# Gated products of two token chunks as seven half-size products in place of eight, with the first chunk's combined product moved ahead of them

## The edit

gated(1) and gated(2) become eight rounds gated(u) over 768 tokens at once. In each round w1 and w2, side by side, with each of the two split in halves of 256 rows, and the two chunks of x, with the same halves of rows, form 2 x 2 blocks of a matrix product, which is made by seven products of two slices each, instead of eight. Four of the seven need sums of weight blocks and three or four sums of columns of x. The column sums are made once; the weight sums are made in every round from w1 and w2, which are read again from HBM into three rotating buffers (two of them the staging tiles): GpSimd makes four sums and one rest, ScalarE the high part. VectorE puts the seven results together from PSUM. The chunk 0 combined product runs ahead of the rounds, and the first weights of the expert stage are loaded after the last round's product g3. The orders of the attention stage's pieces and loads on all engines are also changed in many small places (its functions are the same).

```diff
...
+        acc_r = over("acc", TT * 512, f32r)
+        stage_r = [over(f"stage{s}", 1024, f32r) for s in range(2)]
+        def x_half(t, j, n):
+            if n == 1:
+                return t[:, 2 * j * T:2 * (j + 1) * T].rearrange("p (c t) -> p c t", c=2)[:, :, S:S + NC]
+            return t[:, 2 * j * T:2 * (j + 1) * T].rearrange("p (c b s) -> p c b s", c=2, b=2)[:, :, :, NC:S]
+        def as_half(t, n):
+            return t.rearrange("p (c t) -> p c t", c=2) if n == 1 else \
+                t.rearrange("p (c b s) -> p c b s", c=2, b=2)
+        def g_place(t, d):
+            return t[:, d * T + NC:(d + 1) * T]
+        GT1 = [x_half(t, 0, 2) for t in xt]
+        GT1_32 = x_half(xt32, 0, 2)
+        GT2, GT3 = [[g_place(acc_r, d + x) for x in range(2)] for d in (0, 2)]
+        GT4 = [ahead_r[:, x * 2 * NC:(x + 1) * 2 * NC] for x in range(2)]
+        GT2_32, GT3_32, GT4_32 = g_place(acc, 1), g_place(acc, 3), ahead[:, 2 * NC:]
+        G_X11, G_X12, G_X22, G_X21 = GT2_32, g_place(acc, 0), GT3_32, GT4_32
+        g_raw = [w32[3][:, 0:1024], stage[0][:, :], stage[1][:, :]]
+        g_lo = [wb[1][:, 0:1024], stage_r[0][:, :], stage_r[1][:, :]]
+        g_hi = [wb[0][:, i * 1024:(i + 1) * 1024] for i in range(2)]
+        def g_s(u, i):
+            return [[t[:, i * 256 + c * P:i * 256 + (c + 1) * P] for c in range(2)] for t in (g_hi[u % 2], g_lo[u % 3])]
+        gu3 = [w32[3][:, 1024 + i * NC:1024 + (i + 1) * NC] for i in range(2)]
+        gu2 = [q_sb[:, 0:NC], k_sb[:, 0:NC]]
+        gc21 = v_sb[:, 0:NC]
+        def g_bank(u, i):
+            return 4 * ((u + 1) % 2) + i
...
+            def load_raw(u):
+                b = u % 3
+                if u == 0:
+                    sp.wait_ge(b0_done, FT)
+                elif u < 3:
+                    sp.wait_ge(ab_lo, (0, 6, 8)[u])
+                else:
+                    sp.wait_ge(g3_done, u - 2)
+                for i, w in enumerate((moe_w1, moe_w2)):
+                    sp.dma_start(g_raw[b][:, i * 512:(i + 1) * 512].rearrange("p (c n) -> p c n", c=CT),
+                                 w[:, u * P:(u + 1) * P].rearrange("(c p) n -> p c n", p=P)).then_inc(ld_raw[b], 16)
+            for u in range(FT):
+                load_raw(u)
+            sp.wait_ge(g3_done, FT)
...
-                    pool.wait_ge(b_done, N_LATE)
+                    pool.wait_ge(g3_done, FT)
+                    pool.wait_ge(ab2_made, FT)
...
+            def gated_sums():
+                pool.wait_ge(u_done, 2 * STEPS)
+                pool.wait_ge(x_hi, STEPS)
+                pool.wait_ge(x_lo, STEPS)
+                both_parts(G_X12, 0, 2, x12_made)
+                both_parts(G_X11, 0, 1, x11_made)
+                pool.wait_ge(x12_made, 1)
+                pool.wait_ge(x11_made, 1)
+                pool.tensor_tensor(GT1_32, as_half(G_X12, 2), as_half(G_X11, 2), ALU.subtract).then_inc(gt_sums, 1)
+                pool.wait_ge(x22_made, 1)
+                pool.wait_ge(gt_sums, 1)
+                pool.tensor_tensor(as_half(GT2_32, 2), as_half(G_X22, 2), GT1_32, ALU.subtract).then_inc(gt_sums, 1)
+            def gated_s(u):
+                raw = g_raw[u % 3]
+                a11, a12, a21, a22 = [raw[:, i * 256:(i + 1) * 256] for i in range(4)]
+                pool.wait_ge(ld_raw[u % 3], 32 * (u // 3 + 1))
+                pool.tensor_tensor(a22, a21, a22, ALU.add).then_inc(gs_sums, 1)
+                pool.tensor_tensor(a21, a11, a21, ALU.subtract).then_inc(gs_sums, 1)
+                pool.wait_ge(gs_sums, 4 * u + 2)
+                pool.tensor_tensor(a11, a22, a11, ALU.subtract).then_inc(gs_sums, 1)
+                pool.wait_ge(gs_sums, 4 * u + 3)
+                pool.tensor_tensor(a12, a12, a11, ALU.subtract).then_inc(gs_sums, 1)
+            def gated_s_lo(u):
...
+                pool.wait_ge(gs_hi, u + 1)
+                pool.tensor_tensor(g_lo[u % 3], g_raw[u % 3], f(g_hi[u % 2]), ALU.subtract).then_inc(gs_lo, 1)
+            gated_sums()
+            gated_s(0)
+            gated_s_lo(0)
+            gated_s(1)
+            gated_s_lo(1)
+            gated_s(2)
+            for u in range(2, FT):
+                gated_s_lo(u)
+                if u + 1 < FT:
+                    gated_s(u + 1)
...
+            def gated_s_hi(u):
+                act.wait_ge(gs_sums, 4 * (u + 1))
+                if u < 2:
+                    act.wait_ge(b0_done, FT)
+                else:
+                    act.wait_ge(g3_done, u - 1)
+                copy(g_hi[u % 2], g_raw[u % 3]).then_inc(gs_hi, 1)
+            def gated_copy(u):
+                act.wait_ge(g1_done, u + 1)
+                if u >= 2:
+                    act.wait_ge(ab2_made, u - 1)
+                copy(gu3[u % 2], ps[:, g_bank(u, 0), 0:NC]).then_inc(g1_copied, 1)
+            def ab1_part(u):
+                act.wait_ge(ab1_made, u + 1)
+                copy(abT[1][0][:, u * NC:(u + 1) * NC], gc21).then_inc(ab1_hi, 1)
+            def ab2_part(u):
+                act.wait_ge(ab2_made, u + 1)
+                copy(abT[0][0][:, u * NC:(u + 1) * NC], gu2[u % 2]).then_inc(ab2_hi, 1)
...
+            def gated_raw():
+                dve.wait_ge(u_done, 2 * STEPS)
+                dve.wait_ge(x_hi, STEPS)
+                dve.wait_ge(x_lo, STEPS)
+                both_parts(G_X22, 1, 2, x22_made)
+                dve.wait_ge(ab_lo, AHEAD)
+                both_parts(G_X21, 1, 1, x21_made)
+                dve.wait_ge(gt_sums, 2)
+                dve.tensor_tensor(GT3_32, G_X22, G_X12, ALU.subtract).then_inc(gt3_made, 1)
+                dve.wait_ge(x21_made, 1)
+                dve.tensor_tensor(GT4_32, GT2_32, G_X21, ALU.subtract).then_inc(gt4_made, 1)
+            def gated_t_lo(i):
+                dve.wait_ge(gt_hi, i + 1)
+                if i == 0:
+                    dve.wait_ge(gt_sums, 2)
+                elif i == 1:
+                    dve.wait_ge(gt4_made, 1)
+                t, t32 = ((GT1, GT1_32), (GT2, GT2_32), (GT3, GT3_32), (GT4, GT4_32))[i]
+                rest(t[1], t32, t[0]).then_inc(gt_lo, 1)
+            def second_sum(u):
+                dve.wait_ge(g6_done, u + 1)
+                dve.wait_ge(g1_copied, u + 1)
+                if u >= 2:
+                    dve.wait_ge(ab2_lo, u - 1)
+                dve.tensor_tensor(gu2[u % 2], ps[:, g_bank(u, 1), 0:NC], gu3[u % 2], ALU.add).then_inc(gu2_made, 1)
+            def ab1_rest(u):
+                dve.wait_ge(ab1_hi, u + 1)
+                w = slice(u * NC, (u + 1) * NC)
+                rest(abT[1][1][:, w], gc21, abT[1][0][:, w]).then_inc(ab1_lo, 1)
+            def ab2_product(u):
+                dve.wait_ge(g3_done, u + 1)
+                dve.wait_ge(gu2_made, u + 1)
+                dve.tensor_tensor(gu2[u % 2], ps[:, g_bank(u, 2), 0:NC], gu2[u % 2], ALU.add).then_inc(gc12_made, 1)
+                dve.wait_ge(gc12_made, u + 1)
+                dve.wait_ge(gc22_made, u + 1)
+                dve.tensor_tensor(gu2[u % 2], gu2[u % 2], gu3[u % 2], ALU.mult).then_inc(ab2_made, 1)
+            def ab2_rest(u):
+                dve.wait_ge(ab2_hi, u + 1)
+                w = slice(u * NC, (u + 1) * NC)
+                rest(abT[0][1][:, w], gu2[u % 2], abT[0][0][:, w]).then_inc(ab2_lo, 1)
+            def ab1_product(u):
+                dve.wait_ge(g7_done, u + 1)
+                dve.tensor_tensor(gu3[u % 2], ps[:, g_bank(u, 1), 0:NC], gu3[u % 2], ALU.add).then_inc(gu3_made, 1)
+                dve.wait_ge(g4_done, u + 1)
+                dve.wait_ge(gu3_made, u + 1)
+                if u:
+                    dve.wait_ge(ab1_lo, u)
+                dve.scalar_tensor_tensor(gc21, ps[:, g_bank(u, 3), 0:NC], -1.0, gu3[u % 2], ALU.mult, ALU.add)\
+                    .then_inc(gc21_made, 1)
...
+                dve.wait_ge(g5_done, u + 1)
+                dve.tensor_tensor(gu3[u % 2], ps[:, g_bank(u, 2), 0:NC], gu3[u % 2], ALU.add).then_inc(gc22_made, 1)
+                dve.wait_ge(g2_done, u + 1)
+                dve.wait_ge(gc21_made, u + 1)
+                dve.tensor_tensor(gc21, ps[:, g_bank(u, 0), 0:NC], gc21, ALU.mult).then_inc(ab1_made, 1)
...
-            def gated(t):
-                for i in range(FT * t, FT * t + FT):
-                    ff, late = i % FT, i - AHEAD
-                    for w, bank, done, free in ((wa, 2 * (i % 2), a_done, a_copied), (wb, 2 * (i % 2) + 1, b_done, ab_made)):
-                        if late >= 2:
-                            pe.wait_ge(free, late - 1)
-                        else:
-                            pe.wait_ge(ab0_made, FT - (2, 1, 0, 0)[bank])
-                        for c in range(CT):
-                            for x, y in PASSES:
-                                m = pe.matmul(as_chunk(ps[:, bank, 0:NC], t), w[x][:, c * F + ff * P:c * F + (ff + 1) * P],
-                                              chunk(xt[y][:, c * T:(c + 1) * T], t),
-                                              start=c == 0 and (x, y) == PASSES[0],
```

(225 more changed lines are left out.)

276 lines of the change are left out of this document (142 added, 134 removed).

## The computation

```python
def _attn_ref(q, k, v, M_prev, z_prev, beta):      # B, H, S, D = 2, 8, 576, 64
    local = softmax(causal(q @ k.T / 8)) @ v
    mem_out = (phi(q) @ M_prev) / (phi(q) . z_prev + 1e-6)
    g = sigmoid(beta)
    return g * mem_out + (1 - g) * local

def _moe_ref(x, w1, w2, w3, w_out):                # x [1152, 512], w1, w2 [512, 1024]
    a = x @ w1
    b = x @ w2
    h = a * b @ w3
    return h @ w_out                               # [1152, 512]

def _moe2_ref(x, domain_probs, w1, w2):            # 4 experts
    out = 0
    for e in range(E):
        h = np.maximum(x @ w1[e], 0.0)
        out += p[:, e:e + 1] * (h @ w2[e])
    return out
```

## Where the time went without the edit

| | us |
|---|---|
| median of 3 runs | 714.8 (714.3 to 714.81) |
| profiled execution, its own time | 714.39 |
| its span | 712.6 |
| busy: PE / DVE / ACT / POOL | 699.0 / 390.5 / 273.6 / 244.2 |
| PE busy in 217 to 334 us | all but 0.02 |
| granted TensorE clock, mean | 0.998 |

### Profiler output for the unedited kernel

The page is one execution under the profiler, slowest core; times in us unless marked ns, Lnnn a source line. Parts: engine busy times, 40 slices in busy tenths (PEclk is TensorE's granted clock), DMA queues, the critical chain, the costliest instruction groups (busy, mean ns, idle before and its releaser), DMA issues.

```text
span 712.6 us, 11141 instructions
## 1 busy us (share of the span) xinstructions
PE 699.0 (98%) x4294; PEld 634.9 (89%) x4294; DVE 390.5 (55%) x707; ACT 273.6 (38%) x609; POOL 244.2 (34%) x276
## 2 busy tenths in 40 slices
PE   7999999999999999999999999999999999999998
PEld 6788887788999999999989989899898898998986
DVE  4667777785645212276755756346754366661532
ACT  4656666776634212245422324112432034240210
POOL 3656588876740000154540334102322004340000
PEclk9999999999999999999999999999999999999999
DMA  6552334412001000011210032100122001111002
GB/s 166 153 155 69 76 86 107 120 36 56 19 1 60 1 1 1 0 60 60 60 60 1 0 109 68 59 0 0 59 90 87 0 0 59 66 53 44 15 0 74
DMA packets 44340, 37.99 MB, mean 53 GB/s; under 512 B 32912, under 2 KB 33936, under 8 KB 44304
## 3 DMA queue, kind: packets, MB, share of 16 engines
q1 hardware_dynamic: 42672, 36.18, 17.1%
q10 hardware_dynamic: 1632, 1.34, 0.6%
HBM read 35.15 MB, written 2.36 MB: 53 GB/s over the span
## 4 chain that ended last, share of the span: by engine, by line
PE 92%; DMA 3%; DVE 1%; SPq 1%; ACT 1%; POOL 1%; issue 0%; POOLq 0%
PE ps L1621 28%; PE ps L1582 25%; PE ps L1548 9%; PE ps L1563 7%; PE ps L1351 5%; PE ps L1361 4%; PE ps L1470 3%; PE ps L1443 3%; PE ps L1417 3%; PE ps L1301 1%; PE ps L1458 1%; PE ps L1426 1%; DMA beta_sb<-in_beta_dram 1%; PE ps L1339 1%; PE ps L1421 1%; DMA wa_lo_too<-in_moe_w_dram 1%
## 5 line engine op out<-in xcount | busy, mean ns | idle before, releaser
L1621 PE MATMUL ps<-ht_lo,ht_hi 128*128 128x512 f32 x288 | 112.2, 390 | 0.0
L1621 PE MATMUL ps<-ht_hi,ht_lo 128*128 128x512 f32 x288 | 112.2, 390 | 0.0
L1621 PE MATMUL ps<-ht_hi 128*128 128x512 f32 x288 | 112.0, 389 | 0.0
L734 POOL TENSOR_TENSOR wb_hi_too<-stage 128x512 f32<-128x512 f32 x8 | 10.4, 1299 | 243.2 <-PE ps L1582 124.7
L781 ACT ACTIVATE ht_lo_too<-ps 128x256 f32<-128x256 f32 (+1 forms) x32 | 13.2, 412 | 135.6 <-PE ps L1582 135.6
L1621 PEld LDWEIGHTS ps<-ht_hi 128*128 128x128 f32 x288 | 54.1, 188 | 11.4
L1621 PEld LDWEIGHTS ps<-ht_hi,ht_lo 128*128 128x128 f32 x288 | 54.1, 188 | 10.8
L1621 PEld LDWEIGHTS ps<-ht_lo,ht_hi 128*128 128x128 f32 x288 | 54.1, 188 | 10.6
L759 POOL TENSOR_TENSOR ht_lo<-stage,ht_hi 128x1024 fp32r<-128x1024 f32 x16 | 38.5, 2406 | 72.1 <-ACT ht_hi L781 72.1
L1227 DVE SCALAR_TENSOR_TENSOR ht_lo<-ht_lo_too,ht_hi 128x256 fp32r<-128x256 f32 (+1 forms) x96 | 53.2, 581 | 17.5 <-ACT ht_hi L980 16.4
L1257 DVE SCALAR_TENSOR_TENSOR acc<-ps,dpe,acc 128x512 f32<-128x512 f32 x27 | 20.2, 750 | 76.5 <-PE ps L1621 76.5
(11 more groups left out here) (231 smaller groups left out, 1870.5 us busy)
## 6 DMA issues: line engine op xcount, KB each, us to landing
stage<-in_moe_w_dram SPq DMA_DIRECT2D x39, 512.0 KB, 3.7
q_sb<-in_q_dram SPq DMA_DIRECT2D x16, 128.0 KB, 2.4
v_sb<-in_v_dram SPq DMA_DIRECT2D x16, 128.0 KB, 3.1
wa_lo_too<-in_moe_w_dram SPq DMA_DIRECT2D x4, 512.0 KB, 4.3
wb_lo_too<-in_moe_w_dram SPq DMA_DIRECT2D x4, 512.0 KB, 3.6
out_dram<-acc SPq DMA_DIRECT2D x8, 256.0 KB, 2.0
k_sb<-in_k_dram SPq DMA_DIRECT2D x14, 128.0 KB, 2.3
wb_lo_too<-in_moe_w_out_dram SPq DMA_DIRECT2D x3, 512.0 KB, 4.2
```

The costliest lines, as they stand in the source:

```text
L1621: i_ = pe.matmul(ps[:, 4 + m % 4, :], ht[x][:, at:at + P], x2b[y][:, ff * 512:(ff + 1) * 512], start=i == 0 and (x, y) == PASSES[0], stop= ...
```

## Expected

TensorE, never idle from 217 to 334 us, was taken as the bound: 714.8 - 8.3 (matmuls gone) + 0.9 (net wait at combined(0)) + 3.6 (first expert) = 711.0 us, range 707.3 to 714.6.

## Measured

The edit cost 0.56% of the run time.

| | before | after |
|---|---|---|
| median, us | 714.8 (714.3 to 715.18, 5 runs) | 718.91 (717.6 to 719.77, 5 runs) |
| ratio to before, 95% interval | | 1.0056 (1.0041 to 1.0071) |
| span of the profiled execution | 712.6 | 717.1 |
| busy: PE / DVE / POOL | 699.0 / 390.5 / 244.2 | 696.1 / 438.4 / 297.9 |
| mean granted clock | 0.998 | 0.987 |

The kernel became 0.56% slower, where 0.5% faster was forecast. TensorE has 48 matmuls less to do, and still ends 4.5 us later.

The account below looks back on a forecast made before the run.

Parts of the forecast that it names:

- combined(0) now starts at about 217.3 us ... about 1.2 us of wait: Start of combined(0): its first pass takes 4 us, chunk 0's rests end only at 222 us, so TensorE waits 1.2 us.
- Worth 8.3 us.: Gated stages made into rounds: 48 of 384 matmuls go, worth 8.3 us, all on the path if nothing new is waited for.
- I expect no steady wait: Each 7.3 us round: GpSimd's sums and rest take 5.6 us, leaving perhaps 1.5 us margin after buffers, transfer and ScalarE's copy.
- 3 to 4 us of wait at the first expert.: Rounds to experts: first weights asked for later, chain starts about 8 us later against 1 us more TensorE work.
- The reordered attention stage I take as neutral, within 1.5 us.: Attention stage: the new order of pieces and loads neither gains nor loses more than 1.5 us.
- The strongest rival: Rounds: weight buffers refill too slowly, each of eight rounds waits 1 us, kernel takes 719 us; slower overall given 0.07.

## Afterwards

### Why the prediction was wrong

**The main cause.** The changed kernel is slower because of the seam between the first chunk and the first round. The rounds need eight sums of columns of x (four that put blocks of x together again from high part and rest, four that combine them) and the splits of these last four, on GpSimd, VectorE and ScalarE, and these can only begin when the attention stage has ended, just when VectorE has to make the rests of the first chunk, for which that chunk's combined product, combined(0), now waits. This work does not fit into the time that TensorE has to bridge. With the eight sums left out (and the attention stage in its old order) the kernel took 712.56 us, ratio to before 0.997 (0.9959 to 0.9982); with them, and the same order, 717.87 us, 1.0043 (1.0026 to 1.006). The difference to before moves by 5.2 us, from 2.2 us faster to 3.0 us slower.

**How it acts.** A rest on VectorE that reads both its inputs from SBUF takes 0.5 to 0.56 us for 384 columns when GpSimd is idle, and 2.1 to 2.2 us beside GpSimd's sums of 768 columns, which take 1.9 to 2.0 us each. With combined(0) moved alone in the kernel before, where GpSimd is idle, its waits were 1.1 us in all and the clock stayed at 1.00. In the changed kernel the last rest for combined(0) ends 8.9 us after that product begins; TensorE waits 1.30, 1.29 and 0.94 us; the granted clock falls behind the second of these waits (0.60 in 224 to 226 us) and is 0.50, its 1.2 GHz level, in 226 to 230 us. The product takes 23.8 us for 16.6 us of matmuls. The Trainium skill, SBUF — State Buffer, "Who interferes with whom", says that a tensor_tensor with both inputs in SBUF contends with GpSimd's reads; the same page, "SBUF: two separate sides", says that whichever began first holds the shared pair of ports for its whole instruction. The trace agrees: the slow rests are about as long as the GpSimd instruction beside them (2.17 us against 2.0), while a rest of 384 columns with one input in PSUM took 0.54 us at 235.98 us, in the middle of a GpSimd sum of 256 columns that ran from 235.32 to 236.66 us. The loss is nearly all VectorE's: two GpSimd sums of 768 columns took 1.83 and 1.85 us while VectorE was idle (in the run with GpSimd held back).

**Moving the wait does not remove it.** When GpSimd's sums were held back until the chunk's rests had ended, combined(0) took 18.0 us, but the first round then waited 3.50 us for the last rest of the sums of x, with a clock of 0.69 in the 9 us behind it, and the kernel took 720.05 us. The sums and their rests end at 241.4 us in one order and at 242.6 us in the other, and TensorE could use them from 237.0 us on. So in these two orders the bound is how long both kinds of work take on the two engines together, and the order decided only where TensorE stood still. How much of that length is the interference and how much the work itself is open: no run has the sums without it.

**The step that failed: "combined(0) now starts at about 217.3 us ... about 1.2 us of wait".** It took the end of the first chunk's rests, 222 us, from the trace of before, where GpSimd is idle at that place, and let the change put GpSimd's work there without asking what it does to VectorE. The term was 1.2 us; the loss in this product measured 7.2 us, 3.5 us of it in waits and most of the other in matmuls at the low clock. The number was right for the move by itself: with combined(0) moved alone in the kernel before, the waits were 1.1 us and the kernel took 716.04 us, 1.2 us more than before. The prediction also never worked out when the sums of x themselves would be ready.

**The clock's share.** With the three waits filled with matmuls that nothing reads, the granted clock stayed at 1.00, combined(0) took 22.1 us instead of 23.8, and the ratio to before was 1.0037 (1.0023 to 1.0051) instead of 1.0056 (1.0041 to 1.0071). So the fall of the clock cost 1.7 us in this product, in one profiled execution of each; in both the last rest ended 8.9 us after the product began. The 1.2 us between the two medians are not clear of the intervals. A wait here cost more than its length, but the slow rests are the larger part: 5.5 us of the 7.2 remain at full clock.

**"Worth 8.3 us."** Right: the rounds and the two later products are 528 matmuls, with TensorE busy for all of 243 to 300 us at clock 1.00.

**"I expect no steady wait" in the rounds.** Right: TensorE is idle nowhere in the 57 us, with GpSimd busy for 36.5 us of them and VectorE for 45.1 us. The refills of the weight buffers fit.

**"3 to 4 us of wait at the first expert."** Right in kind, a little large: GpSimd began on the first weights at 308.2 us, when they had landed, 7.4 us later than in the kernel before (8 were forecast), the last column rest ended at 337.65 us, for 330.80 us before, and TensorE waited 2.1 us and 0.3 us at the first expert and 0.5 us ahead of it; with what is lost beside these, 3.2 us between the rounds and the experts.

**"The reordered attention stage I take as neutral, within 1.5 us."** Off in the profiled execution: the second stage began 2.1 us later. One wait of 2.19 us is in the attention stage, for a rest that stood behind one of 1024 columns; that one took 3.19 us beside GpSimd's (2.39 us), for 1.22 us in the kernel before, and the clock was 0.66 in 135 to 140 us, just behind the wait. With the old order back, the kernel took 717.87 us, 1.0 us less, which the intervals don't separate from zero. The five profiled executions with the old order began their second stage at 217.3 to 218.3 us, the three with the new one at 218.3 to 219.9 us. How much of this is the order's stays open.

**The strongest rival** was named at 719 us, and the time came out there, but for another reason: not one of its eight waits in the rounds occurred, so its number was right by luck.

### What to carry to other kernels

When a change takes work off the bottleneck engine and gives it to idle ones, ask what those engines' new work does to each other before taking any duration from the trace of before: a VectorE instruction with two SBUF inputs beside a GpSimd one took up to four times as long (2.17 us for 0.55). Work out for each new input when it can first be ready, from the event that allows it, and when the bottleneck engine first wants it; here the sums of x were ready 22.0 us after TensorE began the product ahead of the rounds, and wanted 17.6 us after it. Where the work at a seam is longer than what bridges it, changing its order can just move the wait, as it did here. Starting it earlier, making it shorter, or putting more independent matmuls in front of it would follow from this account; no run tried any of them.

### What was not expected of the hardware

TensorE waited 1.30, 1.29 and 0.94 us with three matmuls between each two waits, and the granted clock was 0.60 from 224 to 226 us and 0.50 from 226 to 230 us, the lower of its two levels (1.2 GHz). With 16 matmuls that nothing reads in these waits it stayed at 1.00, though 1.1 us of wait were left (0.26, 0.28 and 0.60). What that was worth was less than the slowed matmuls suggest: from 226.27 to 231.24 us 15 matmuls took 4.97 us for 2.6 us at full clock, 2.4 us more, and filling the waits made the product only 1.7 us shorter, since its inputs came no sooner. For the whole kernel the medians are 717.68 and 718.91 us, with intervals that overlap.
